# P times v in one run of six key tiles, and a score of the next unit ahead of its maximum and exponential

### What does this kernel compute?

```python
def _attn_ref(q, k, v, centroids):
    ...
    mask = q_assign[:, :, :, None] == k_assign[:, :, None, :]
    scores = scale * np.matmul(q, k.transpose(0, 1, 3, 2))
    scores = np.where(mask, scores, -1000000000.0)
    scores = scores - np.max(scores, axis=-1, keepdims=True)
    attn = np.exp(scores)
    attn = attn / (np.sum(attn, axis=-1, keepdims=True) + 1e-09)
    return np.matmul(attn, v)

    # then, on x of 1536 x 512:
    h = (x @ w1) * (x @ w2) @ w3;  x = h @ w_out            # first layer
    h = x @ w_in;  g = h * clip(h + 3, 0, 6) / 6;  g @ w_out  # second layer
```

### What does the change do?

PE does all six key tiles of P times v in one run, behind score(s + 6), where it did three behind the transposes of slot s and three there. Behind that run it does score(s + 8) directly after score(s + 7); before, it was score(s + 2) of the next unit, first thing there. VectorE takes its maximum before the reciprocals, the copy of group 6 and x; ScalarE its exponential before the copies of groups 7 and 8 and x's high part.

```diff
@@ ScalarE, head of a unit
                 if u < UNITS:
                     exp(s + 1)
+                    exp(s + 2)
                 if u:
                     group_copies(s - 1)
                 mix_high(0, "attention", s)
...
-                exp(s + 2)
                 group_copies(s)
@@ VectorE, head of a unit
                 s = ST * u
+                if u < UNITS:
+                    row_max(s + 2)
                 if u:
                     reciprocals(u - 1)
                     group_copies(s - 2)
                 if u >= 2:
                     x_normed(u - 2)
-                if u < UNITS:
-                    row_max(s + 2)
@@ TensorE
                 s = ST * u
-                if u < UNITS:
+                if u == 0:
                     score(s + 2)
-                if u == 0:
                     fold(7, 6, 8)
                 if u:
                     transposes(s - 1)
...
                 transposes(s)
-                if u:
-                    for t in range(ST // 2):
-                        p_times_v(u - 1, t)
                 transposes(s + 1)
                 score(s + 4)
...
                 if u < UNITS - 1:
                     score(s + 6)
                 if u:
-                    for t in range(ST // 2, ST):
+                    for t in range(ST):
                         p_times_v(u - 1, t)
                 if u < UNITS - 1:
                     score(s + 7)
+                    score(s + 8)
                 if head(u + 4):
                     logits(u + 4)
                 transposes(s + 4)
```

### Where does the old version spend its time?

One profiled execution on the slowest core, in us unless ns is written; L12 is line 12 of the kernel. 1 busy time (PEld: TensorE's weight loads), 2 busy tenths in 40 slices (PEclk: granted clock), 3 DMA queues, 4 the chain that ended last, 5 costly groups with the idle time before them and its releaser, 6 DMA issues.

```text
span 707.0 us, 12650 instructions
## 1 busy us (share of the span) xinstructions
PE 696.5 (99%) x4451; PEld 617.5 (87%) x4451; DVE 528.4 (75%) x774; ACT 406.3 (57%) x786; POOL 392.5 (56%) x404
## 2 busy tenths in 40 slices
PE   8999999999999999999999999999999999999998
PEld 6787676776767676999999999999999999999998
DVE  6228787878878796677997777878988487875684
ACT  6316566656665575444545544577776587875551
POOL 5954553453354465897978995847672445531000
PEclk9999999999999999999999999999999999999999
DMA  8646765665566413545257535277653579899404
GB/s 287 190 114 190 199 131 130 164 165 139 138 157 153 97 30 95 185 161 131 49 134 210 181 88 149 73 176 178 161 111 103 157 206 227 183 258 228 133 16 134
DMA packets 65582, 106.30 MB, mean 150 GB/s; under 512 B 12016, under 2 KB 44272, under 8 KB 63984
## 3 DMA queue, kind: packets, MB, share of 16 engines
q1 hardware_dynamic: 51552, 79.75, 39.2%
q0 software_dynamic: 5760, 20.97, 15.9%
q10 hardware_dynamic: 8208, 4.77, 2.4%
HBM read 67.67 MB, written 21.54 MB: 126 GB/s over the span
## 4 chain that ended last, share of the span: by engine, by line
PE 79%; DVE 9%; issue 4%; ACT 3%; POOL 3%; DMA 1%; SPq 0%; ACTq 0%; POOLq 0%; DVEq 0%
PE ps L1661 17%; PE ps L1663 16%; PE ps L1662 16%; PE ps L1789 9%; PE ps L1775 9%; PE ps L1763 5%; PE ps L1765 4%; DVE pair L1519 2%; DVE g_lo L1525 2%; POOL b_lo L735 1%; DVE part L1500 1%; PE ps L1730 1%; DMA wo_raw<-in_wo 1%; DVE neg_max L1379 1%; ACT b_hi L1051 1%
## 5 line engine op out<-in xcount | busy, mean ns | idle before, releaser
L735 POOL TENSOR_TENSOR b_lo<-stage,b_hi 128x512 fp32r<-128x512 f32 x66 | 84.6, 1282 | 61.9 <-ACT b_hi L1051 61.9
L1379 DVE TENSOR_REDUCE neg_max<-ps 128x1 f32<-128x768 f32 x96 | 91.2, 951 | 23.8 <-PE ps L1765 23.6
L956 ACT ACTIVATE probs<-ps,neg_max 128x768 f32<-128x768 f32 x96 | 86.9, 905 | 32.8 <-DVE neg_max L1379 31.6
L1661 PE MATMUL ps<-b_hi,o_hi 128*128 128x256 f32 x336 | 95.1, 283 | 0.3 <-DVE o_lo L1537 0.3
L1663 PE MATMUL ps<-b_hi,o_lo 128*128 128x256 f32 x336 | 95.0, 283 | 0.0
L1662 PE MATMUL ps<-b_lo,o_hi 128*128 128x256 f32 x336 | 95.0, 283 | 0.0
L1775 PEld LDWEIGHTS ps<-ident,probs 128*128 128x128 f32 x576 | 65.2, 140 | 18.9 <-issue 8.3
L1775 PE MATMUL ps<-ident,probs 128*128 128x128 f32 x576 | 79.3, 276 | 0.0
L1450 DVE COPY probs_t<-ps 128x512 f32<-128x512 f32 x96 | 63.9, 682 | 16.5 <-PE ps L1775 16.2
L1537 DVE TENSOR_TENSOR o_lo<-pair,o_hi 128x768 fp32r<-128x768 f32 x56 | 55.0, 996 | 22.1 <-ACT o_hi L1175 21.8
L1500 DVE TENSOR_TENSOR part<-part,ps 128x384 f32<-128x384 f32 x96 | 52.4, 548 | 24.4 <-PE ps L1663 16.7
(11 more groups left out here) (143 smaller groups left out, 1910.1 us busy)
## 6 DMA issues: line engine op xcount, KB each, us to landing
qk_ops<-qk_split SPq DMA_DIRECT2D x32, 384.0 KB, 5.6
pair<-pair POOLq DMA_DIRECT2D x32, 384.0 KB, 6.8
stage<-in_w SPq DMA_DIRECT2D x46, 256.0 KB, 3.5
w_sum<-in_wq SPq DMA_DIRECT2D x32, 256.0 KB, 3.9
stage<-in_wq SPq DMA_DIRECT2D x28, 256.0 KB, 2.9
qk_raw<-in_qk SPq DMA_DIRECT2D x16, 384.0 KB, 4.9
qk_ops<-qk_split SPq DMA_DIRECT2D x32, 192.0 KB, 5.1
sum_in<-w_sum SPq DMA_DIRECT2D x16, 384.0 KB, 4.3
```

What stands on the lines that cost most here:

```text
L735: nc.gpsimd.tensor_tensor(b_lo[n % 2][:, cols], stage[n % 2][:, cols], b_hi[n % 2][:, cols].bitcast(F32), ALU.subtract).then_inc(s_lo[half ...
L956: nc.scalar.activation(probs[g % PROBS][:].rearrange("p (a b) -> p a b", a=2), scores[g % 2], ACT.Exp, bias=neg_max[:, g:g + 1], scale=1.0 ...
L1379: nc.vector.tensor_reduce(neg_max[:, g:g + 1], scores[g % 2], AX.XY, ALU.max, negate=True).then_inc(s_max, 1)
L1661: nc.tensor.matmul(psum, w_hi, m_hi, start=start, stop=False, skip_group_check=read_between)
```

### How long did it take before?

| | |
|---|---|
| time, median of 3 runs | 708.9 us (708.13 to 709.42) |
| the profiled execution: its time, its span | 708.84 us, 707.0 us |
| TensorE clock granted in it | 0.999 |
| PE busy | 696.5 us (99%) |
| DVE busy | 528.4 us (75%) |
| ACT busy | 406.3 us (57%) |
| row maximum, DVE L1379, 96 of them | 91.2 us, 951 ns each |
| exponential, ACT L956, 96 of them | 86.9 us, 905 ns each |
| P times v, PE L1789, 384 matmuls | 68.8 us, 494 ns each |

### Faster or slower?

New time over old: 1.0664, so slower.

The changed kernel took 756.42 us (median of 4, 754.14 to 757.51) against 709.16 us of the kernel before in the same comparison: a ratio of 1.0664, 95% interval 1.0635 to 1.0693. It is 47 us slower, where 720 us with a range of 711.5 to 726 were predicted. The profiled execution has a span of 755.3 us.

What follows compares the result with a forecast made beforehand. PE was taken to set the pace, then a chain over VectorE: 14.5 to 14.9 us a unit against 13.90, 9 to 15 us over 15 units, taken as 11 us. Forecast 720 us, range 711.5 to 726.

Steps and rivals of the forecast that it cites:

- closed chain: From score(s + 7) through VectorE's work, best_of's release and P times v back again: 14.5 to 14.9 us a unit.
- The last three units: Units at attention's end, without best_of, said to give less of the 9 to 15 us over 15 units.
- The hidden waits: PE's waits inside a 13.90 us unit of the kernel before, about 0.8 us; all else is PE work.
- The strongest way to the other side: best_of not late, VectorE's queue ahead; only waits go, about 0.4 us a unit: 703 us; chance of faster 0.09.

### Why the direction was right and the size four times too small

**What made the kernel slower.** The changed kernel takes 756.4 us against 709.2 because TensorE reaches the transposes of the hot columns (marks of each token's cluster, made by GpSimd, which TensorE turns into mask rows) before GpSimd has made them: it waits 1.95 us in a typical unit, 24.3 us in all, and in eight of eleven units its clock then falls to half (granted clock 0.50), which costs another 1.6 us (17.5 against 15.95 us a unit; 13.90 before). Of the 48 us between the two profiled executions 34 arise in the eleven middle units, the rest mainly from unit 13 on. With GpSimd's hot columns put ahead of x's low part (what the rounded high part leaves of an earlier unit's result), and nothing else touched, the kernel took 724.5 us: 32 of the 47 us hang on that order. This share contains most of the clock's, priced below; the shares are not to be added.

**The step that failed.** The prediction's sum held one closed chain, from the second score ahead of a unit over VectorE to the release by best_of (VectorE's reading of the cluster logits, which frees a bank for TensorE), and named no other engine's product that would be late. That chain is real: with the order on GpSimd turned, VectorE worked 8.1 us without a gap where the sum had 7.9 to 8.3, and units took 14.52 us, in its 14.5 to 14.9. But at 0.62 us over the 13.90 of before it is worth about 7 us in eleven units. So the direction was no luck, but the cause named for it is the small one. Another chain was longer: two maxima on VectorE and its x, ScalarE's exponential and two copies, x's high part, x's low part on GpSimd, then three operations for the hot columns. It was not looked at, though the trace of the kernel before shows how little lead it had. There, on GpSimd's timeline:

```profile
153.54 1.00 POOL L692 TENSOR_TENSOR x_lo<-x_raw,x_hi 128x384 fp32r<-128x384 f32 x1 [6.84 <-PE ps L1775]
154.50 0.52 POOL L684 TENSOR_TENSOR hot_cols<-hot,best 128x192 fp32r<-128x192 f32 x1
155.10 0.54 POOL L687 TENSOR_SCALAR hot_cols<-hot_cols 128x96 fp32r<-128x96 f32 x1
155.72 0.54 POOL L688 TENSOR_SCALAR hot_cols<-hot_cols 128x96 fp32r<-128x96 f32 x1
```

The columns were done at 156.26 us and TensorE took them at 157.11: a lead of 0.85 us. Both ways start at the first score behind a run of P times v. In one middle unit of each kernel, in us after that score's start:

| kernel | columns done | TensorE gets to them | its wait |
|---|---|---|---|
| before | 7.63 | 8.48 | none |
| P times v in one run, nothing else | 7.64 | 6.76 | 1.02 |
| score ahead with the early maximum and exponential, nothing else | 8.61 | 9.10 | none |
| both, ScalarE's exponential back in its old place | 7.72 | 6.83 | 1.03 |
| both: the changed kernel | 8.60 | 6.80 | 1.95 |

Where TensorE waits, the third column is the modelled end of its last matmul before the wait. Putting P times v in one run takes 2.08 us of it out of TensorE's way, and TensorE gets there 1.7 us earlier; the early exponential makes the columns 0.9 us later. The score itself, moved ahead, still stands on that way and changes next to nothing (the second and fourth rows). The lead of 0.85 us is gone and a wait stands in its place, which is the difference of the two columns and the 0.15 us from GpSimd's end to TensorE's start. GpSimd is busy 6.15 of 14 us in a middle unit of the kernel before; its idle time lay in one piece ahead of an operation that comes late.

**The parts do not add.** P times v in one run alone cost 19 us (727.4), the score ahead with its orders alone 10 (718.2), both 47. The columns that come 0.9 us later find TensorE later too as long as P times v is split, and cost no wait; behind the single run they cost all of it. With the run alone TensorE waited 1 us a unit and its clock stayed at 1.00; with both it waited 2 us and the clock fell in most units. With ScalarE's exponential back behind its copies and x's high part the kernel took 729.8 us.

**The clock was not in the sum.** The prediction has no term for it, and it is worth 12 to 13 us: with nine matmuls of no use filling the wait the kernel took 743.2 us, 13 us less than with TensorE idle; by the ratios of both comparisons, 1.0499 against 1.0664, it is 11.7 us. The Trainium skill, "TensorE: Matmul & The Clock Gate", section "HAM oscillation — how this bites in real kernels", describes a kernel that waits in each round of its loop and so starts every round at the low clock. The trace here agrees in kind: granted 0.50 behind the wait, twelve transposes in 2.53 us where they take 1.47 at full clock. But the waits of that kernel are given there as about 3 to 5 us, and here 1.95 us were enough in eight of eleven units.

**The last three units** cost 12.3 us, where the prediction expected less than in the others: it counted only that best_of is absent there, and not that GpSimd, ScalarE and VectorE there make the mixes of x for the next stage, so that a late x holds up exponentials (TensorE waits 1.54 and 1.17 us for two of them); which of the mixes holds them stays open. With these three units in the old order the kernel took 744.1 us. Some of it is clock again, granted 0.50 from about 276 to 282 us. Nor did the sum hold there with GpSimd's order turned: that kernel took 724.5 us, inside the forecast's range, but of its 16 us over the kernel before about 9 arose from unit 13 on, where two units took 16.64 and 16.39 us against about 13.5. That its total came near the forecast is luck.

**The hidden waits.** The prediction took 0.8 us of a unit in the kernel before for hidden waits, by an estimate without a working. One of 0.20 to 0.27 us can be seen: twelve transposes took 1.43 us where they take 1.23 in the changed kernel at full clock (106.67 to 107.90), or 2 x 0.58 as two sixes. With this wait avoided by another split of P times v (three key tiles, one and two) the unit took 14.00 us, not less than 13.90, as the extra joints between transposes and P times v cost as much and more (0.17 us for one alone). How much of the other 0.5 us was wait no run separates. The strongest way to the other side, 703 us, was reached by none of the orders tried: with the score ahead alone and ScalarE in its old order, the kernel took 711.5 us.

### What carries over to other kernels?

When work is moved out of a stretch on the fullest engine, list every other engine's product that is first used at the end of the stretch. Measure both ways to it from a common start, and subtract from its lead what the one way loses and the other gains, however idle its engine is; the shortest lead decides, not the busiest engine. An engine that runs in order should make what the fullest engine waits for before what can come later: here that order on GpSimd was worth 4.5% of the kernel. And a repeated wait on TensorE can cost more than its length through the clock (here 1.95 us and 1.6 more, in eight of eleven units), so price it from a row at either clock level.

### What did the runs show of the hardware that was not expected?

The waits of TensorE in the units of the changed kernel are alike to 0.01 us (1.94 and 1.95), but behind some the clock fell and behind others not: three intervals of 15.95 us and eight of about 17.5. Waits of 1.0 us did not bring it down in the profiled run of the kernel with only P times v in one run (clock 1.000), nor did one of 1.93 us there; in the kernel with ScalarE's old order it stayed at 1.00 behind eleven waits of 1.03 us and fell during one of 1.99. What decides in a given unit stays open.

Transposes follow the clock: at the same place behind the wait, twelve took 1.47 us in a unit of the changed kernel where the clock stayed at 1.00 and 2.76 in the next one, where it was 0.50 from 122.8 to 125.6 us.

```profile
106.67 1.47 PE L1775 MATMUL ps<-ident,probs 128*128 128x128 f32 x12
...
122.82 2.76 PE L1775 MATMUL ps<-ident,probs 128*128 128x128 f32 x12
```

The Trainium skill, "TensorE: Matmul & The Clock Gate", section "Part 4: PE-mode transpose", says that the full rate does not engage for transposes. Here they ran at both levels; whether transposes alone would hold the clock up, no run here shows.
